# Order of VectorE, GpSimd, ScalarE and loads in the first attention units and the first block of a gated-recurrence and two-MLP kernel

## What was changed

In the first three units: `own_state(0, 1)` on GpSimd moves ahead of `second_rates`, and the wait of `own_state` on the carried product drops out for the second half of chunk 1 (and is one unit weaker for chunk 0); VectorE does both first normalisers ahead of the last sigmoid, the scan `gate_decays(1)` ahead of the third normaliser, and `outputs(0, 2)` straight behind `normalised(0, 2)`. The 64 repeated features of each x1 of these units are copied by ScalarE (`first_rest`) in place of two VectorE products, and the transposes wait for that copy. GpSimd does `gated(0, 1)` right behind `gated(0, 0)`, waits for the scan ahead of both splits of `w_in`, and does `second_inputs` behind them. The warm-up matmuls are 23 in place of 27, at other places. In block 0: other slots for sigmoid halves, `w_in` pieces 4 to 7 and `w_out` pieces 3 and 5; `split_out_lo` of pieces 5 and 7 one unit earlier; in every block the normaliser goes ahead of the probabilities and the state; the loads of raw pieces stand at other places in SyncE's order.

```diff
--- before.py
+++ after.py
@@ -47,7 +47,7 @@
 EXPS, RATES, SCORES, PROBS, GATE0, GATE1, STATE = "exps", "rates", "scores", "probs", "gate0", "gate1", "state"
 OUTPUTS, READ, TURN = "outputs", "read", "turn"
 FIRST_SLOTS = {EXPS: {3: 0, 6: 1, 9: 2, 12: 3}, SCORES: {3: 0, 7: 1, 10: 2, 13: 3}, RATES: {4: 0, 7: 1, 10: 2, 14: 3},
-               GATE0: {3: 0, 6: 1, 10: 2, 13: 3}, GATE1: {5: 0, 9: 1, 12: 2}, PROBS: {5: 0, 8: 1, 11: 2, 15: 3},
+               GATE0: {3: 0, 7: 1, 12: 2, 14: 3}, GATE1: {5: 0, 10: 1, 13: 2}, PROBS: {5: 0, 8: 1, 11: 2, 15: 3},
                STATE: {6: 0, 9: 1, 12: 2}, OUTPUTS: {7: 0, 10: 1, 13: 2}, READ: {8: 0, 11: 1, 14: 2}, TURN: {9: 0, 12: 1, 15: 2}}
 UNIT_SLOTS = {EXPS: {1: 1, 6: 2, 11: 3}, SCORES: {2: 1, 7: 2, 12: 3}, RATES: {3: 1, 8: 2, 14: 3},
               GATE0: {2: 1, 7: 2, 12: 3}, GATE1: {1: 0, 6: 1, 11: 2}, PROBS: {4: 1, 9: 2, 15: 3},
@@ -57,14 +57,14 @@
 PIECES = 8
 RAW_IN, RAW_OUT = 2, 2
 
-LATE_IN = {1: 2, 2: 3, 5: 4, 6: 5, 9: 6, 10: 7}
-LATE_OUT = {3: 2, 6: 3, 8: 4, 10: 5, 12: 6, 14: 7}
+LATE_IN = {1: 2, 2: 3, 4: 4, 7: 5, 10: 6, 13: 7}
+LATE_OUT = {3: 2, 5: 3, 8: 4, 9: 5, 12: 6, 14: 7}
 PT = FT // PIECES
 SWAP_IN, SWAP_OUT = 1, LAG + 1
 
 ROUND = 12582912.0
 INV_2PI = 0.15915494309189535
-WARM = (5, 6, 4, 8, 4)
+WARM = (5, 2, 3, 1, 8, 4)
 TWO_PI_HI = 6.28125
 TWO_PI_LO = 0.0019353071795864769
 HALF_PI = 1.5707963267948966
@@ -216,6 +216,7 @@
         g_stored = sem("g_stored")
         gates_in1 = sem("gates_in1")
         xh_done = sem("xh_done")
+        rest_done = sem("rest_done")
         xT_done = sem("xT_done")
         h_done = sem("h_done")
         out_done = sem("out_done")
@@ -495,36 +496,36 @@
             store_gates(g_dram, G_s[1].rearrange("p (c t) -> p c t", c=TILES), 1).then_inc(scratch, 16)
             wait_count(x1_done, 2)
             load_kvo(0, 4)
-            load_raw_in(w1i, 2)
             sp.wait_ge(gate_exp, 3)
             store_gates(e_dram, keep[:, TILES:CHUNKS, :], 1).then_inc(scratch, 16)
+            load_raw_in(w1i, 2)
             load_raw_in(w1i, 3)
             sp.wait_ge(scratch, 32)
             sp.wait_ge(g_stored, 16)
             sp.wait_ge(e_stored, 16)
             load_unit_decays(0, 3)
             load_raw_out(w1o, 2)
+            load_raw_out(w1o, 3)
             load_unit_decays(0, 4)
+            load_raw_in(w1i, 4)
             wait_count(x1_done, 3)
             load_q3(0, 5)
             load_kvo(0, 5)
-            load_raw_out(w1o, 3)
+            load_raw_in(w1i, 5)
             load_unit_decays(0, 5)
-            load_raw_in(w1i, 4)
-            load_raw_in(w1i, 5)
             load_scores(6)
             load_raw_out(w1o, 4)
             load_raw_in(w1i, 6)
+            load_raw_out(w1o, 5)
             load_carried(6)
             load_scores(7)
             load_raw_in(w1i, 7)
-            load_raw_out(w1o, 5)
             load_values(6)
+            load_raw_out(w1o, 6)
             load_carried(7)
             load_scores(8)
-            load_raw_out(w1o, 6)
+            load_raw_out(w1o, 7)
             load_values(7)
-            load_raw_out(w1o, 7)
             load_carried(8)
             load_scores(9)
             load_values(8)
@@ -674,8 +675,10 @@
                 last.then_inc(done, 1)
 
             def unit_transpose(b, c):
-                pe.wait_ge(x1_done, unit(b, c) + 1)
-                if not first(b, c):
+                if first(b, c):
+                    pe.wait_ge(rest_done, c + 1)
+                else:
+                    pe.wait_ge(x1_done, unit(b, c) + 1)
                     pe.wait_ge(xT_done, unit(b, c))
                 if isinstance(b, int) and unit(b, c) == TILES:
                     pe.wait_ge(cols_done, 4)
@@ -853,12 +856,13 @@
             warm_up(WARM[1], acc[2])
             unit_within(0, 2)
             unit_carried(0, 2)
+            warm_up(WARM[2], acc[2])
             unit_transpose(0, 0)
-            warm_up(WARM[2], acc[2])
+            warm_up(WARM[3], acc[2])
             unit_transpose(0, 1)
-            warm_up(WARM[3], acc[2])
+            warm_up(WARM[4], acc[2])
             unit_transpose(0, 2)
-            warm_up(WARM[4], acc[2])
+            warm_up(WARM[5], acc[2])
             over_the_row(slot)
 
 
@@ -921,6 +925,11 @@
             def x_hi(b, c, dst):
                 act.wait_ge(T_done, unit(b, c) + 1)
                 round_turned(dst, turn_bank(b, c), c % TILES).then_inc(xh_done, 1)
+
+            def first_rest(c):
+
+                act.wait_ge(x1_done, c + 1)
+                copy(x1[:, c % 2, DM:DM + REM], x1[:, c % 2, 2 * P:DM]).then_inc(rest_done, 1)
 
             def g_round(row, i):
                 act.wait_ge(out_done, (slot_before(row.tile(i)) + 1) * TILES + OUT_FREE)
@@ -1065,9 +1074,12 @@
             split_out_hi(0)
             split_in_hi(1)
             split_out_hi(1)
+            first_rest(0)
+            first_rest(1)
             x_hi(0, 0, xT[:, 0])
+            x_hi(0, 1, xT[:, 0])
             gate_scale(1)
-            x_hi(0, 1, xT[:, 0])
+            first_rest(2)
             x_hi(0, 2, xT[:, 0])
             gate_weights(1)
             act.wait_ge(g_stored, 16)
@@ -1204,11 +1216,15 @@
                     dve.wait_ge(normed_done, 1)
                     dve.wait_ge(sig_done, 2 * unit(b, c) + 2)
                 gate = o_s[:, c % BUFS, :].rearrange("p (h d) -> p h d", h=HEADS)
-                h, d = divmod(2 * P, HD)
-                n = HD - d
-                o = output_heads(b, c, 1)
-                tt(x1[:, p, DM:DM + n], o[:, h - SIDE, d:HD], gate[:, h, d:HD], ALU.mult)
-                tt(x1[:, p, DM + n:DM + REM], o[:, h + 1 - SIDE, 0:HD], gate[:, h + 1, :], ALU.mult)
+                if first(b, c):
+                    if c == 2:
+                        dve.wait_ge(T_done, 1)
+                else:
+                    h, d = divmod(2 * P, HD)
+                    n = HD - d
+                    o = output_heads(b, c, 1)
+                    tt(x1[:, p, DM:DM + n], o[:, h - SIDE, d:HD], gate[:, h, d:HD], ALU.mult)
+                    tt(x1[:, p, DM + n:DM + REM], o[:, h + 1 - SIDE, 0:HD], gate[:, h + 1, :], ALU.mult)
                 for e in range(2):
                     heads = slice(SIDE * e, SIDE * (e + 1))
                     last = tt(x1[:, p, 0:DM].rearrange("p (h d) -> p h d", h=HEADS)[:, heads, :],
@@ -1258,14 +1274,14 @@
             def slot(row, i):
                 if i % FT == FT - 1 and row.unit(i, TURN):
                     x_lo(*row.unit(i, TURN), xT[:, 1 - row.half(i)])
+                if u := row.unit(i, READ):
+                    normaliser(*u)
                 if u := row.unit(i, PROBS):
                     probs(*u)
                 if u := row.unit(i, STATE):
                     state(*u)
-                if u := row.unit(i, READ):
-                    normaliser(*u)
-                    if row.starts(0, i):
-                        outputs(*u)
+                if (u := row.unit(i, READ)) and row.starts(0, i):
+                    outputs(*u)
                 if exists(row, i) and not row.in_mlp2(i):
                     dve.wait_ge(lin_done, row.tile(i) + 1)
                     tt(g_of(row.tile(i)), h_bank[i % 2][:, 0:BLOCK], t_f[:, i % 2, :], ALU.max).then_inc(max_done, 1)
@@ -1360,15 +1376,15 @@
             sigmoid(0, 2, 0)
             state(0, 2)
             normaliser(0, 0)
+            normaliser(0, 1)
             sigmoid(0, 2, 1)
-            normaliser(0, 1)
             outputs(0, 0)
             outputs(0, 1)
+            gate_decays(1)
             normaliser(0, 2)
             normalised(0, 2)
-            gate_decays(1)
+            outputs(0, 2)
             x_lo(0, 0, xT[:, 0])
-            outputs(0, 2)
             x_lo(0, 1, xT[:, 0])
             x_lo(0, 2, xT[:, 0])
             over_the_row(slot)
@@ -1436,8 +1452,9 @@
 
                 pool.wait_ge(own_step, 3)
                 for u in range(SUBS if c < CHUNKS - 1 else 1):
-                    if not (isinstance(b, int) and unit(b, c) + u < 2):
-                        pool.wait_ge(O_done, unit(b, c) - 1 + u)
+                    read = unit(b, c) - 1 + (u if c > 1 else 0)
+                    if read > 0:
+                        pool.wait_ge(O_done, read)
                     pool.wait_ge(F_done, middle(b, c) + u)
                     heads = lambda x: x.rearrange("p (g n) -> p g n", n=PACK * VD)
                     mine = own[0:ROWS, :, :].rearrange("p i d -> p (i d)").unsqueeze(1)
@@ -1545,16 +1562,16 @@
             own_state(0, 0)
             first_keys(2)
             first_scaled(1)
+            own_state(0, 1)
             second_rates()
-            own_state(0, 1)
             first_scaled(2)
             own_state(0, 2)
             gated(0, 0)
+            gated(0, 1)
+            pool.wait_ge(G_done, 2)
+            split_in_lo(0)
+            split_in_lo(1)
             second_inputs()
-            gated(0, 1)
-            split_in_lo(0)
-            pool.wait_ge(G_done, 2)
```

(10 more changed lines are left out.)

## The computation

```python
def _attn_ref(q, k, v, i_gate, f_gate, o_gate):        # q,k,v,o_gate 4x8x768x40, gates 4x8x768
    for t in range(S):
        m_new = np.maximum(f_gate[:, :, t] + m, i_gate[:, :, t])
        f_stab = np.exp(f_gate[:, :, t] + m - m_new)
        i_stab = np.exp(i_gate[:, :, t] - m_new)
        m = m_new
        C = f_stab[:, :, None, None] * C + i_stab[:, :, None, None] * np.einsum('bhd,bhe->bhde', vt, kt)
        n = f_stab[:, :, None] * n + i_stab[:, :, None] * kt
        h_tilde = np.einsum('bhde,bhe->bhd', C, qt)
        denom = np.maximum(np.abs(np.einsum('bhd,bhd->bh', n, qt)[:, :, None]), 1.0)
        y[:, :, t] = h_tilde / denom / (1.0 + np.exp(-o_gate[:, :, t]))

def _moe_ref(x, w_in, w_out):                          # x 3072x320, w_in 320x2048, w_out 2048x320
    h = x @ w_in
    return np.maximum(0.01 * h, h) @ w_out

def _moe2_ref(x, w_in, w_out):                         # the same shapes, other weights
    h = x @ w_in
    return (h * np.cos(h)) @ w_out

# reference: _moe2_ref(_moe_ref(_attn_ref(...) as 3072x320, moe weights), moe2 weights), fp32
```

## Where the time went without the edit

| what | value |
|---|---|
| time, median of 3 runs | 827.16 us (826.39 to 828.55) |
| the profiled execution | 825.49 us, span 823.7 us, mean granted clock 0.997 |
| TensorE (PE) matmul busy | 808.4 us, 98% of the span |
| VectorE (DVE) busy | 629.7 us, 76% |
| ScalarE (ACT) busy | 465.8 us, 57% |
| GpSimd (POOL) busy | 347.1 us, 42% |
| chain that ended last | PE 85%, DVE 6%, issue 2%, POOL 2%, ACT 1%, DMA 1% |

### One profiled run, no edit

One profiled execution on the slowest core, in us unless ns is written; L12 is line 12 of the kernel. 1 busy time (PEld: TensorE's weight loads), 2 busy tenths in 40 slices (PEclk: granted clock), 3 DMA queues, 4 the chain that ended last, 5 costly groups with the idle time before them and its releaser, 6 DMA issues.

```text
span 823.7 us, 18134 instructions
## 1 busy us (share of the span) xinstructions
PE 808.4 (98%) x6961; PEld 784.6 (95%) x6961; DVE 629.7 (76%) x1377; ACT 465.8 (57%) x1034; POOL 347.1 (42%) x350
## 2 busy tenths in 40 slices
PE   8898999999999999999999999999999999999998
PEld 6797899999999999999999999999999999999998
DVE  8697777777677777777644588888888888888896
ACT  5354443433443344334346677767676767777776
POOL 5776634343433443433016643333333333333332
PEclk9999999999999999999999999999999999999999
DMA  9575322432323233322024400201020202020000
GB/s 295 181 202 182 115 80 94 141 124 98 115 80 129 82 122 126 114 90 84 2 96 125 158 27 19 102 11 63 1 73 1 73 1 72 1 73 1 1 25 25
DMA packets 36952, 70.10 MB, mean 85 GB/s; under 512 B 3524, under 2 KB 24068, under 8 KB 36868
## 3 DMA queue, kind: packets, MB, share of 16 engines
q1 hardware_dynamic: 36820, 68.91, 25.4%
q10 hardware_dynamic: 48, 0.05, 0.0%
HBM read 56.95 MB, written 11.99 MB: 84 GB/s over the span
## 4 chain that ended last, share of the span: by engine, by line
PE 85%; DVE 6%; issue 2%; POOL 2%; ACT 1%; DMA 1%; SPq 1%; DVEq 0%; POOLq 0%; ACTq 0%
PE h L695 31%; PE acc L708 12%; PE acc L710 12%; PE acc L709 12%; PE s L695 10%; PE x L673 2%; PE s L636 2%; PE s L651 2%; DVE r_f L1283 2%; PE s L616 1%; PE s L666 1%; DMA raw_in<-w1i 1%; DVE r_f L1281 1%; DVE g_f L1291 0%; DMA e_dram<-r_f 0%
## 5 line engine op out<-in xcount | busy, mean ns | idle before, releaser
L695 PE MATMUL h<-xT,w_in 128*128 128x384 f32 x1536 | 306.6, 341 | 0.5 <-DVE xT L1248 0.5
L695 PEld LDWEIGHTS h<-xT,w_in 128*128 128x128 f32 x1536 | 266.8, 188 | 4.7 <-DVE xT L1248 0.6
L867 ACT ACTIVATE t_f<-h 128x384 f32<-128x384 f32 x192 | 94.3, 491 | 281.2 <-PE h L695 279.9
L708 PE MATMUL acc<-w_out,g_hi 128*128 128x320 f32 x756 | 237.2, 314 | 2.2 <-POOL w_out L1539 1.4
L710 PE MATMUL acc<-w_out,g_lo 128*128 128x320 f32 x756 | 233.6, 309 | 0.0
L709 PE MATMUL acc<-w_out,g_hi 128*128 128x320 f32 x756 | 232.2, 307 | 0.0
L1581 POOL TENSOR_TENSOR g_lo<-g_f,g_hi 128x384 fp32r<-128x384 f32 x123 | 125.9, 1024 | 203.9 <-ACT g_hi L867 203.9
L1271 DVE TENSOR_TENSOR g_f<-h,t_f 128x384 f32<-128x384 f32 x128 | 71.0, 555 | 108.5 <-ACT t_f L867 108.2
L708 PEld LDWEIGHTS acc<-w_out,g_hi 128*128 128x128 f32 x756 | 142.0, 188 | 3.7 <-POOL w_out L1539 1.8
L709 PEld LDWEIGHTS acc<-w_out,g_hi 128*128 128x128 f32 x756 | 142.1, 188 | 0.0
L710 PEld LDWEIGHTS acc<-w_out,g_lo 128*128 128x128 f32 x756 | 141.8, 188 | 0.0
(11 more groups left out here) (163 smaller groups left out, 836.9 us busy)
## 6 DMA issues: line engine op xcount, KB each, us to landing
qk_s<-qk SPq DMA_DIRECT2D x24, 512.0 KB, 4.7
kvo_s<-kvo SPq DMA_DIRECT2D x24, 484.0 KB, 4.9
x_dram<-stage SPq DMA_DIRECT2D x8, 960.0 KB, 4.2
xT<-x_dram SPq DMA_DIRECT2D x8, 960.0 KB, 4.8
D<-g_dram SPq DMA_DIRECT2D x42, 128.0 KB
qe<-q SPq DMA_DIRECT2D x24, 160.0 KB, 2.9
out<-x SPq DMA_DIRECT2D x24, 160.0 KB, 1.8
eG_b<-e_dram SPq DMA_DIRECT2D x42, 80.0 KB
```

The source lines that it names most:

```text
L695: last = nc.tensor.matmul(bank[:, 0:BLOCK], w(a), x[:, k, :], start=(n == 0), stop=(n == 7))
L708: nc.tensor.matmul(acc[t][:, 0:DM], hi[:, r], w_out[:, 0, j, :], start=(j == 0), stop=False)
L867: copy = lambda o, i, **k: nc.scalar.activation(o, i, ACT.Copy, **k)
```

## Timing with the edit

Faster: a run takes 0.8% less time than it did.

The kernel after takes 821.62 us (median of 4 runs, 819.85 to 821.87), the kernel before 827.59 us in the same comparison (826.39 to 828.55): 0.992 of its time, 95% interval 0.9905 to 0.9936. In a second comparison it took 821.4 us (6 runs), ratio 0.9935 (0.9913 to 0.9957). The change makes the kernel faster by 5 to 6 us.

What follows compares the result with a forecast made beforehand. TensorE was taken to bound the kernel from about 90 us on, and waits to bound the start. 1.5 us from the first units plus 3 us from block 0 gave 4.5 us, to 822.7 us, 8 times in 10 within 819.5 to 826.2.

Steps and rivals of the forecast that it cites:

- The first units: Ahead of block 0: reordered work brings its first product some 2 us earlier, of which about 1.5 us survive.
- the gate columns queued on GpSimd: Right behind block 0's first product: the second half's gate columns still queue on GpSimd, leaving about 1.5 of 2 us.
- Block 0: In block 0: earlier loads, splits and normaliser save some 4 us, less about 1 us for piece 7; 3 us net.
- The wait ahead of the state products: In block 0: TensorE's 3.9 us wait ahead of two state products loses about 2 us.
- the one for w_out: In block 0: TensorE's 1.4 us wait for a late split of w_out goes.
- the low clock, charged with about 1: In block 0: the stall lowers the granted clock to 0.83 for 10 us, worth about 1 us; most goes.
- Splitting the pieces earlier: In block 0: loading and splitting pieces earlier, with the normaliser ahead of the probabilities, saves some 4 us.
- Less 1 us for piece 7 of w_in: In block 0: piece 7 of w_in, now split one slot before use, costs about 1 us.
- The way to the other side: Moved loads queue on SyncE, piece 7's late split stalls TensorE 3 us or more, clock drops: 829.9 us; slower with 0.07.

Runs made afterwards that it cites:

- the fastest kernel: Kernel after, with second half's inputs ahead of the scan, columns ahead of the second w_in split, and piece 4 split at slot 5, not 4: 819.12 us (0.9902).
- the gate columns first: Kernel after, with GpSimd doing the second half's inputs ahead of the scan and its columns ahead of the second split of w_in: 822.19 us (0.9939).

## Looking back

### Why the prediction was right

The prediction was 822.7 us, 4.5 us less than before, and the measured time is 821.62 us, 6.0 us less than the kernel before in the same comparison. The main cause of the measured gain is block 0: new slots and loads for the weight splits, with the normaliser ahead of the probabilities, take away most of TensorE's stalls in front of two state products. Its wait there falls from 3.9 to 0.7 us, a wait of 1.4 us for w_out and the low clock that followed the first stall go, and from slot 5 of block 0 to block 1 the kernel needs 43.2 us in place of 48.7. The forecast named the waits of block 0 that go, and that what is won ahead of block 1 passes to the end (from there on both kernels need 728 us). Its two terms were missized in opposite directions, 1.5 + 3 us forecast for about 0 + 5.5 measured, and that the sum came so near is in part luck.

- **The first units, forecast 1.5 us surviving of about 2.** The first product does come earlier, by 3.1 us (31.72 against 34.85 us, with only this part changed and an equally quick start). Nothing measurable survives: with that part alone the kernel took 827.13 us, 827.03 without. The prediction named what could eat it, the gate columns queued on GpSimd, and charged 0.5 us. In fact the columns came only 0.9 us earlier with this part alone (34.3 against 35.2 us), since GpSimd now does both splits of w_in and the second half's inputs behind the scan, where one split was before. TensorE stood idle for 1.5 us, and the next 24 matmuls took 7.2 us there, and 6.0 us in the whole change, in place of 4.5 us, as the granted clock fell to 0.50 (1.2 GHz) behind the idle time. The step that failed is the size of that term: the wait was charged with 0.5 us and measured 1.5, and the low clock behind it, another 1.5 us in the whole change, was not counted.
- **Block 0, forecast 3 us net.** It gave 5.5 us from slot 5 on. The wait ahead of the state products shrank by 3.2 us, where 2 were forecast, the one for w_out by the 1.4 us forecast, and the late piece of w_in cost 0.9; the rest, some 1.8 us by our estimate from these numbers, is mostly the low clock, charged with about 1. Three parts were put back one at a time, and each costs time: with the w_in splits' old slots the kernel took 825.63 us, with the normaliser back 823.36 us, with the old order of loads 830.31 us, against 821.4 to 821.6 us. Their costs, 4.2, 2.0 and 8.7 us, add up to far more than the gain, so they are not independent. The order of the loads, which the prediction named mainly as a risk, is the one that the rest can't do without: with all else changed and the loads as before the kernel is 3.3 us slower than the kernel before (1.1 to 4.3 us by the interval); in its profile ScalarE waits 1.7 us for a raw piece of w_in and 2.5 us for one of w_out, and TensorE behind it.
- **"Splitting the pieces earlier".** That step fits w_out (pieces 3 and 5 are split earlier, and the 1.4 us wait is gone; this part was not tried by itself) and is wrong for w_in. Of w_in only piece 4 is split earlier, and that costs time; pieces 5, 6 and 7 are split later, by 1, 1 and 3 slots. That they are out of the way is what counts: with the old slots two splits stand ahead of the outputs of the unit before, and TensorE waits 3.4 us in place of 0.7 ahead of the second state product. The 2.3 us ahead of the first came back with no single part put back, so which of them removed it is open.
- **Less 1 us for piece 7 of w_in.** Right: TensorE waits 0.9 us at slot 14 for its split. In the fastest kernel, splitting it a slot earlier removed this wait and moved the time by nothing measurable (819.45 against 819.12 us).
- **The way to the other side, 829.9 us.** Held-up loads and a stall of 3 us by piece 7 with another clock drop did not happen in the change. It was the old order of the loads that held pieces up beside the new slots, at 830.3 us.
- **What the prediction missed.** Piece 4 is split at slot 4 ahead of slot 5's probabilities. Block 0's half alone took 825.75 us because of it, and 820.59 us with piece 4 at slot 5: TensorE's wait there falls from 2.1 to 0.6 us and the low clock behind it goes. In the whole change the slip costs little, since TensorE comes late to slot 5 anyway. So what the first units lose and this slip hide each other: taking away the wait for the columns alone gave nothing (822.19 us), and taking away both gave 819.12 us, 2.3 us less than the kernel after in the same set of runs and, with the one that has piece 7 moved too, the fastest. Block 0's half with piece 4 at slot 5 and no change of the first units is by its median (820.59 us) no slower than the whole change; whether the first units then add something is not settled: the intervals overlap, while the profile of the fastest kernel reaches block 1 0.65 us sooner than this one's (90.06 against 90.71 us) in spite of a start that was 1.7 us slower.

### What to carry to other kernels

When several waits follow each other on the engine that bounds the kernel, find the next one before counting the gain of the first: here 3.1 us won ahead of block 0 ended in a wait right behind its first product, and with that one gone, in another at slot 5. Put long bulk work of an engine behind the short work that the bounding engine waits for in the next slot; moving one 1.8 us split across one slot boundary was worth 4 to 5 us in one kernel. When an engine's wait is moved ahead of its bulk work, that work no longer fills the wait and stands behind it instead. Count with an idle stretch of TensorE the slow stretch that may follow it, and undo the parts of a change one at a time: their effects did not add here.

### What the runs showed of the hardware

- VectorE is held up beside GpSimd. `g_lo`, a VectorE subtraction of 128x384 values with both inputs in SBUF, took 0.55 us at most in every one of the 57 cases in the profile after with no GpSimd instruction under way, and up to 2.25 us beside one; in the kernel with piece 4 later it took 2.39 us across a split of 1.57 us. The probabilities, of which one input is in PSUM, took 0.74 us for the pair in each line shown. The Trainium skill, "SBUF — State Buffer", section "Who interferes with whom", says that a VectorE instruction with two SBUF inputs contends with a GpSimd instruction that reads SBUF, for a pair of ports that is locked exclusively; these rows agree for VectorE's side.
- Idle time of TensorE was often followed by half clock: 1.54 us idle by 24 matmuls at 6.0 us in place of 4.5, 2.1 us idle by a 10 us window with a granted clock of 0.66. The length of the idle stretch alone doesn't set the price: 1.60 us ahead of a state product in the kernel before, and 1.48 us in the kernel with the normaliser back, were followed by windows at 1.00, and 2.53 us with the gate columns first by one at 0.83.
- The same first 16 matmuls took 2.1 us in one profile and 3.9 us in another, with the same start. The Trainium skill, "TensorE: Matmul & The Clock Gate", section "What's actually happening", says that the point at which the clock rises varies between runs of one kernel. These durations fit it, but no kernel was profiled with both, so no run here shows it. A difference of under 2 us between two profiled spans says nothing here before this is taken out.
